# Second group of the convolution: tap products in interleaved pairs, added by eight reductions

### What does this kernel compute?

```python
def _attn_ref(x, weight_gen):            # x (4, 4096, 192), weight_gen (4, 4096, 8 heads, 7 taps)
    w = weight_gen - np.max(weight_gen, axis=-1, keepdims=True)
    w = np.exp(w)
    w = w / (np.sum(w, axis=-1, keepdims=True) + 1e-09)
    x_pad = ...                          # 6 zero rows ahead of each sequence
    x_unf = x_pad[:, idx, :].reshape(B, S, K, H, group)      # K = 7, H = 8, group = 24
    return np.einsum('bshk,bskhg->bshg', w, x_unf).reshape(B, S, D)

def _moe_ref(x, w_in, w_out):            # x (16384, 192), w_in (192, 2048), w_out (2048, 192)
    h = x @ w_in
    g = np.where(h >= 1, h, np.where(h <= -1, 0.0, (h + 1) ** 2 / 4))
    return g @ w_out
```

### What does the change do?

Each tap product of the second group gets a place of its own in a new tile, `second_taps`, which keeps products 2j and 2j + 1 in neighbouring words (so a product is written with a step of two words). VectorE no longer adds product by product. It sums four values per element by a reduction over two pairs, a quarter of the steps at a time: four early pieces over the products 0 to 3, after the tiles 3 to 6, written to the free eighth place, and four late pieces over products 4 to 6 and the early sum, after the tiles 7 to 10, written to `conv[1]`. The waits of GpSimd for VectorE go. GpSimd's order of work changes: four products, three splits, three products, then the other splits. The first softmax maximum of the next pair moves from tile 8 to tile 13, and `shift` and the last `out_low` move.

```diff
@@ -27,7 +27,8 @@
                9: ("out", 3)}
 
 
-SECOND_SUMS_AFTER = {4: (1, 2), 7: (3, 4), 10: (5, 6)}
+SECOND_SUMS_AFTER = {3: (0, 0), 4: (0, 1), 5: (0, 2), 6: (0, 3), 7: (1, 0), 8: (1, 1), 9: (1, 2), 10: (1, 3)}
+EARLY_TAPS = 4
 
 WARM_PRODUCTS = (16, 4)
 W_CHUNKS = 4
@@ -41,7 +42,7 @@
 MAIN = 32
 
 SOFTMAX_AFTER = {2: ("max",), 7: ("sum", "inverse")}
-FIRST_SOFTMAX_AFTER = ({8: ("max",), 15: ("sum", "inverse")}, {2: ("max",), 10: ("sum", "inverse")})
+FIRST_SOFTMAX_AFTER = ({13: ("max",), 15: ("sum", "inverse")}, {2: ("max",), 10: ("sum", "inverse")})
 EXP_AFTER, FIRST_EXP_AFTER = 7, (14, 10)
 EPS = 1e-9
 
@@ -98,6 +99,7 @@
 
         conv = [sb(f"conv{b}", [P, STEP, CH]) for b in range(2)]
         tap = [sb(f"tap{b}", [P, STEP, CH]) for b in range(3)]
+        second_taps = sb("second_taps", [P, (K + 1) // 2, STEP, CH, 2])
 
 
         rest_parts = sb("rest_parts", [P, STEP, 2 * REST], F32R)
@@ -156,7 +158,8 @@
         first_main_turned = sem("first_main_turned")
         first_xt_high_done = sem("first_xt_high_done")
         second_tap_made = sem("second_tap_made")
-        second_tap_added = sem("second_tap_added")
+        second_early_summed = sem("second_early_summed")
+        second_piece_summed = sem("second_piece_summed")
         first_tap_summed = sem("first_tap_summed")
         first_conv_done = sem("first_conv_done")
         hidden_done = sem("hidden_done")
@@ -415,7 +418,7 @@
                                     ).then_inc(conv_done, 1)
 
         def second_place(k):
-            return conv[1] if k == 0 else tap[(k - 1) % 3]
+            return second_taps[:, k // 2, :, :, k % 2]
 
         def convolve_second(pool):
 
@@ -426,21 +429,17 @@
 
             pool.wait_ge(x_loaded[1], 16 * QUADS)
             pool.wait_ge(taps_ready, 2)
-            pool.wait_ge(first_conv_done, 1)
-            taps(0, 4)
+            taps(0, EARLY_TAPS)
             out_low(pool, nc.gpsimd, 1).then_inc(out_low_done, 1)
             in_low(pool, nc.gpsimd, 4).then_inc(in_low_done, 1)
             in_low(pool, nc.gpsimd, 5).then_inc(in_low_done, 1)
-
-            pool.wait_ge(second_tap_added, 2)
-            taps(4, 5)
-            out_low(pool, nc.gpsimd, 2).then_inc(out_low_done, 1)
-
-            pool.wait_ge(second_tap_added, 4)
-            nc.gpsimd.memset(x_in[0][:, 0:PAD, :], 0.0).then_inc(x_padded, 1)
+            taps(EARLY_TAPS, K)
             in_low(pool, nc.gpsimd, 6).then_inc(in_low_done, 1)
             in_low(pool, nc.gpsimd, 7).then_inc(in_low_done, 1)
-            taps(5, K)
+            out_low(pool, nc.gpsimd, 2).then_inc(out_low_done, 1)
+            pool.wait_ge(first_conv_done, 1)
+            nc.gpsimd.memset(x_in[0][:, 0:PAD, :], 0.0).then_inc(x_padded, 1)
+            out_low(pool, nc.gpsimd, W_CHUNKS - 1).then_inc(out_low_done, 1)
 
         def wait_rest_low(eng, pair, b):
 
@@ -532,12 +531,11 @@
             def lows(pair, b):
                 wait(pool, rest_high_done, pair, 2, b + 1)
                 rest_low(nc.gpsimd, b).then_inc(rest_low_done, 1)
-                if is_second(pair, b):
-                    shift(pool, nc.gpsimd, *after(pair, b))
-                    out_low(pool, nc.gpsimd, W_CHUNKS - 1).then_inc(out_low_done, 1)
                 wait(pool, xt_high_done, pair, 2, b + 1)
                 wait(pool, hidden_done, pair, 2 * NT, NT * (b - 1))
                 main_low(nc.gpsimd, b).then_inc(xt_low_done, 1)
+                if is_second(pair, b):
+                    shift(pool, nc.gpsimd, *after(pair, b))
 
             def late_taps():
 
@@ -740,17 +738,19 @@
                 nc.vector.transpose(columns(main_turn, pair, b), by_block(conv[b][:, :, 0:MAIN])
                                     ).then_inc(main_turned, 1)
 
-            def second_sum(k):
-
-                if k in (1, 2):
-                    dve.wait_ge(in_low_done, 6)
-                elif k in (3, 4):
-                    dve.wait_ge(out_low_done, 3)
-                dve.wait_ge(second_tap_made, K if k > 4 else k + 1)
-                if k > 1:
-                    dve.wait_ge(second_tap_added, k - 1)
-                nc.vector.tensor_tensor(conv[1][:], conv[1][:], second_place(k)[:], ALU.add
-                                        ).then_inc(conv_done if k == K - 1 else second_tap_added, 1)
+            def second_sum(late, piece):
+
+                steps = slice(piece * STEP // 4, (piece + 1) * STEP // 4)
+                pairs = slice(2, 4) if late else slice(0, 2)
+                to = conv[1][:, steps, :] if late else second_place(K)[:, steps, :]
+                dve.wait_ge(second_tap_made, K if late else EARLY_TAPS)
+                if late:
+                    dve.wait_ge(second_early_summed, piece + 1)
+                if late and piece == 3:
+                    dve.wait_ge(second_piece_summed, 3)
+                done = second_early_summed if not late else (conv_done if piece == 3 else second_piece_summed)
+                nc.vector.tensor_reduce(to, second_taps[:, pairs, steps, :, :].rearrange("p k t c i -> p t c k i"),
+                                        AX.XY, ALU.add).then_inc(done, 1)
 
             def turn_rest(pair, b):
                 wait_rest_low(dve, pair, b)
@@ -830,8 +830,7 @@
                             sum_outputs(*before(pair, b))
                         gate(pair, b, n)
                         if b == 0 and is_first(pair) and n in SECOND_SUMS_AFTER:
-                            for k in SECOND_SUMS_AFTER[n]:
-                                second_sum(k)
+                            second_sum(*SECOND_SUMS_AFTER[n])
                         if not is_last(pair):
                             steps = FIRST_SOFTMAX_AFTER[b] if is_first(pair) else SOFTMAX_AFTER
                             for step in steps.get(n, ()):
```

### What does the profiler show before the change?

The page is one execution under the profiler, slowest core; times in us unless marked ns, Lnnn a source line. Parts: engine busy times, 40 slices in busy tenths (PEclk is TensorE's granted clock), DMA queues, the critical chain, the costliest instruction groups (busy, mean ns, idle before and its releaser), DMA issues.

```text
span 1200.3 us, 21363 instructions
## 1 busy us (share of the span) xinstructions
PE 1189.5 (99%) x6720; PEld 1071.1 (89%) x6720; DVE 802.8 (67%) x1337; ACT 900.7 (75%) x1776; POOL 776.3 (65%) x546
## 2 busy tenths in 40 slices
PE   8999999999999999999999999999999999999998
PEld 7889989899999999999889899999999999998888
DVE  6867666666666666666666666666666666666665
ACT  6777777777777777777777777777777777777775
POOL 7598667755678655776556776557765567766500
PEclk9999999999999999999999999999999999999999
DMA  8202122220222201222102222012221022220000
GB/s 170 40 12 60 19 44 44 44 43 0 44 44 44 44 24 20 44 44 44 38 5 44 44 44 44 23 21 44 44 44 37 7 44 44 44 44 22 1 36 14
DMA packets 172248, 45.33 MB, mean 38 GB/s; under 512 B 161221, under 2 KB 163653, under 8 KB 172229
## 3 DMA queue, kind: packets, MB, share of 16 engines
q1 hardware_dynamic: 167284, 44.29, 17.3%
q10 hardware_dynamic: 4944, 0.80, 0.5%
HBM read 24.62 MB, written 12.58 MB: 31 GB/s over the span
## 4 chain that ended last, share of the span: by engine, by line
PE 94%; DVE 2%; POOL 1%; ACT 1%; issue 0%; DMA 0%; ACTq 0%; DVEq 0%; POOLq 0%
PE slot L875 48%; PE acc L901 46%; POOL tap L385 1%; DVE gate_low L719 0%; DVE conv L752 0%; DVE slot L713 0%; DMA x_in<-in_x 0%; ACT gate_high L600 0%; DVE tap L385 0%; POOL in_rest_low L511 0%; POOL in_main_low L511 0%; POOL out_parts L517 0%; ACT square L595 0%; POOL conv L385 0%; ACT half_relu L589 0%
## 5 line engine op out<-in xcount | busy, mean ns | idle before, releaser
L901 PE MATMUL acc<-out_parts,gate_high 128*128 128x384 f32 x2048 | 612.1, 355 | 1.2 <-DVE out_sb L769 1.2
L719 DVE TENSOR_TENSOR gate_low<-slot,gate_high 128x512 fp32r<-128x512 f32 x512 | 353.9, 691 | 382.0 <-ACT gate_high L600 382.0
L901 PE MATMUL acc<-out_parts,gate_low 128*128 128x192 f32 x2048 | 512.8, 250 | 0.0
L589 ACT ACTIVATE half_relu<-slot 128x512 f32<-128x512 f32 x512 | 308.3, 602 | 249.3 <-PE slot L875 242.4
L901 PEld LDWEIGHTS acc<-out_parts,gate_high 128*128 128x128 f32 x2048 | 384.2, 188 | 31.2 <-DVE out_sb L769 8.5
L901 PEld LDWEIGHTS acc<-out_parts,gate_low 128*128 128x128 f32 x2048 | 389.5, 190 | 18.4
L713 DVE SCALAR_TENSOR_TENSOR slot<-slot,square 128x512 f32<-128x512 f32 x512 | 353.4, 690 | 0.8 <-ACT square L595 0.8
L600 ACT ACTIVATE gate_high<-slot 128x512 fp32r<-128x512 f32 x512 | 304.1, 594 | 30.2 <-DVE slot L713 29.4
L595 ACT ACTIVATE square<-half_relu 128x512 f32<-128x512 f32 x512 | 324.7, 634 | 0.0
L385 POOL TENSOR_TENSOR tap<-x_in,tap_w 128x768 f32<-128x768 f32 x186 | 288.1, 1557 | 2.2 <-DVE conv L752 2.2
L413 POOL TENSOR_TENSOR conv<-conv,tap 128x768 f32<-128x768 f32 x120 | 222.9, 1858 | 0.0
(11 more groups left out here) (69 smaller groups left out, 532.4 us busy)
## 6 DMA issues: line engine op xcount, KB each, us to landing
x_in<-in_x SPq DMA_DIRECT2D x122, 132.0 KB, 3.0
out<-out_sb SPq DMA_DIRECT2D x31, 384.0 KB, 2.9
xt_rest<-rest_turn SPq DMA_DIRECT2D x30, 256.0 KB, 2.3
gen_in<-in_weight_gen SPq DMA_DIRECT2D x122, 28.0 KB, 2.2
out_raw<-in_moe_w_out SPq DMA_DIRECT2D x4, 384.0 KB, 4.7
in_main<-in_moe_w_in SPq DMA_DIRECT2D x8, 64.0 KB, 3.7
in_main<-in_moe_w_in SPq DMA_DIRECT2D x4, 128.0 KB, 4.3
in_rest<-in_moe_w_in SPq DMA_DIRECT2D x4, 128.0 KB, 4.3
```

The costliest lines, as they stand in the source:

```text
L589: nc.scalar.activation(half_relu[n % 2][:], tile_slot(n)[:], ACT.Relu, scale=0.5, bias=0.5).then_inc(relu_done, 1)
L719: nc.vector.tensor_tensor(gate_low[GATE_AT[n]][:], tile_slot(n)[:], gate_high[GATE_AT[n]][:].bitcast(F32), ALU.subtract).then_inc(gate_low ...
L901: ins = nc.tensor.matmul(dst, stationary, moving, start=(n == 0 and j == 0), stop=(n == NT - 1 and j == 1))
```

### How fast was the old version?

| what | value |
|---|---|
| median of 3 runs | 1202.32 us (1202.2 to 1202.43) |
| the profiled execution, its own time | 1202.09 us |
| its span in the profile | 1200.3 us |
| PE busy | 1189.5 us (99%) |
| ACT busy | 900.7 us (75%) |
| DVE busy | 802.8 us (67%) |
| POOL busy | 776.3 us (65%) |
| share of PE in the chain that ended last | 94% |
| granted TensorE clock | 1.00 of full speed |

### Did it help?

The kernel needs nearly the same time, 0.32% less.

| kernel | median | runs |
|---|---|---|
| before | 1202.21 us (1202.05 to 1202.43) | 7 |
| after | 1198.32 us (1198.12 to 1198.72) | 7 |

The ratio is 0.9968, with a 95% interval of 0.9956 to 0.9979: 3.9 us faster. The profiled execution took 1198.72 us, its span is 1196.9 us.

What follows compares the result with a forecast made beforehand. TensorE bounds from about 63 us; only its 3.8 us of first-group waiting can be won. Sums cost VectorE 5.8 us, pieces 2.4 us, so it gains 3.4 us and nearly all waiting goes: 1198.8 us, 3.5 us faster, range 1197.3 to 1201.4 us.

Steps and rivals of the forecast that it cites:

- 3.8 us of waiting: TensorE's waits in the first group: 2.6 us for gate_low and 1.2 us for evicted outputs; nearly all should go.
- 5.8 us: VectorE's delay from the sums before: some 7.8 us of adds and waits, less 0.67 us hidden per pair.
- 0.97 us: Estimated VectorE time of a 768-value piece, from a 256-value reduction at 0.416 us and a 768 add at 1.0 us.
- 0.3 us a piece, 2.4 us in all: What eight pieces add to VectorE's time, each standing in its own idle gap of 0.67 us.
- 3.4 us: VectorE's predicted gain in the first group, with its tile staying below TensorE's pace.
- GpSimd is in time: Four products of 1.55 us before the first piece, all seven with three splits before the fifth: just in time.
- The fear of 0.25 us more per product: GpSimd writing every other word may cost this; the fifth piece would wait about 1 us, partly felt by TensorE.
- the case in which strided writes or interleaved reads run at half rate: Strongest way to the other side: VectorE waits or works 5 us longer than thought, time about 1204.5 us.
- the 1.16 us wait for the weight splits: VectorE's waiting for GpSimd at the sums, counted with 0.55 us more in the 7.8 us the sums cost.

### Why was the prediction right, and what it left out?

The prediction was 1198.8 us, in a range of 1197.3 to 1201.4 us; measured were 1198.32 us, against 1202.21 us before. The main cause: in the first group TensorE no longer waits for VectorE. These waits fell from 3.8 us (2.6 us for `gate_low`, 1.2 us for the evicted outputs) to 0.5 us, and from 20 to 65 us TensorE started 249 products where it had started 227. It takes four things together, each of which loses the gain or most of it when undone alone: the sums stand one piece to a tile (in two bunches 1202.83 us), they read one input (adds of two SBUF inputs at the same places 1207.83 us), that input lies in neighbouring words (the values 768 words apart 1202.41 us), and GpSimd makes the last three products without waiting for the early sum (with that wait 1201.24 us).

- **What bounds the kernel: right; how much could be won: near, partly by luck.** TensorE bounds from about 63 us on, and only its waits in the first group could be won. With sums cut to a quarter the time was 1198.29 us, the same as after the change, so this gain is spent to the end. The prediction counted 3.8 us of waiting and gave 3.5 us of gain; measured were 3.9 us. Of the 3.8 us, 0.5 us is a wait at the first full tile that the sums have no part in and that is still there, so 3.3 us could be won in what it counted. The other 0.6 us of the gain must lie in gaps too short for the list of waits: by the count, 22 products more are some 3.9 us (an estimate, at 2.29 us for a tile of 13 products). So one part was counted that could not be won and one that could was not, and the two nearly cancel.
- **What the sums cost before: right.** The prediction had 5.8 us. From the start of the gate to the next `gate_low` the three pairs of adds took 3.82, 2.56 and 3.17 us, where a tile without sums takes 1.35 us: 9.55 - 4.05 = 5.5 us.
- **What a piece costs: its duration right, its net price too high.** Estimated were 0.97 us, measured 0.94 us. Net of the idle gap the prediction took 0.3 us a piece, 2.4 us in all; over the eight pieces the same stretches sum to 11.78 us, less 8 x 1.35 us = 10.80 us, which is 1.0 us. Busy times of neighbouring instructions overlap at their ends, so that 0.94 us nearly fits into a gap shown as 0.67 us. So VectorE gained some 4.5 us and not 3.4 us. It did not matter, since TensorE had become the limit by then.
- **What the layout is worth: feared from the wrong side.** The estimate of a piece came from a reduction over neighbouring values, and the prediction named the reading of interleaved words as a danger. It is their absence that costs: with the four values 768 words apart a piece took 1.56 us, a tile with a piece 2.69 us against TensorE's 2.29 us, and the gain was zero. The page "SBUF — State Buffer" of the Trainium skill, section "Door 1: The DMA port swizzle (why `[64,N]` ≈ `[32,N]`)", tells of 16-byte lines that need two hits each for full rate; the trace agrees with it: two neighbouring words to a pair ran at 0.94 us, four neighbouring words at 0.94 us, single words at 1.56 us. How long a line is, these runs do not show.
- **GpSimd is in time: right.** Strided products took 1.52 us each, and the last ended 0.9 us ahead of the fifth piece. The fear of 0.25 us more per product did not come true. Nor did the case in which strided writes or interleaved reads run at half rate; its 1204.5 us also does not follow from the prediction's own terms, as 5 us on top of 1198.8 us are 1203.8 us. When GpSimd was made to wait for the early sum, the fifth piece waited 3.46 us and the time was 1201.24 us.
- **Why GpSimd had been held at all: the gap in the reasoning.** The prediction took the 1.16 us wait for the weight splits as plain loss, and GpSimd's freedom as free. Neither is so. An add with two inputs in SBUF, beside a busy GpSimd, took 6.63 us instead of 0.96 us, and ended 0.81 us after GpSimd fell idle; with GpSimd freed and the adds left in pairs the kernel took 1208.47 us. Taking away just VectorE's wait for the splits gave 1202.13 us against 1202.4 us, no difference that can be told, as the first pair then took 2.74 us instead of 2.05 us. In the kernel before, GpSimd was idle during each of the three pairs (from 29.26 to 31.43 us around the first, for instance): the waits had kept the two apart. The reduction has one input and took 0.94 us all eight times, seven of them beside GpSimd's products and splits, and so made the freedom usable. In this the prediction was lucky: the new form avoids a cost that it had not seen. The page "SBUF — State Buffer" of the Trainium skill, section "Who interferes with whom", says that a VectorE instruction with two SBUF inputs contends with a GpSimd instruction that reads SBUF, and that one with at most one SBUF input does not, outside the modes that use both of VectorE's port pairs; the traces agree with both (6.63 us for the add, 0.94 us for the reduction).
- **The moved maximum: no part of it.** Put back after tile 8, it left the time at 1198.26 us. The moves of `shift` and of the last `out_low` were not undone alone; the kernel with the sums in two bunches has both and gains nothing, so they do not suffice.

The adds themselves are no worse than reductions once GpSimd is out of the way: spread one to a tile and with the second half of GpSimd's weight splits cut to narrow strips, they took 0.94 to 0.95 us from 33 us on, and the kernel 1198.41 us. Still open is when a blocked add gets in. With adds spread and GpSimd working fully, 8 of 11 runs took 1200.4 to 1201.7 us and 3 took about 1207 us (6.3 us more for the same program); only the first kind was profiled.

### What carries over to other kernels?

Before you free an engine from a wait, ask what else the wait kept apart: look at the durations of the instructions that will now run side by side, above all VectorE's with two inputs in SBUF next to GpSimd's. Cut the side work of the engine that is late into pieces not much longer than its idle gap and place one to a gap: here 0.94 us in a gap of 0.67 us cost 0.1 us, 1.56 us lost the whole gain, and in two bunches the same work lost 4.5 us. Do not take a list of waits for the whole loss; count the work done in a stretch as well. If a reduction's values come from several producers, have them written next to each other, since the writer paid next to nothing for a step of two words and the reader 0.6 us a piece without it.

### What did the hardware show beyond that?

- GpSimd can keep VectorE out over several instructions in a row: with one add of two inputs in place of each reduction, the first add took 8.55 us and spanned five of GpSimd's and part of a sixth, while with the adds spread one to a tile adds and splits took turns and those that collided lost about 0.5 to 1.1 us each. How it is decided who goes next, no run shows.
- A long stop costs TensorE more than the stop. After 5.65 us of waiting in the kernel with free GpSimd and paired adds, its products ran at a granted clock of 0.50 (1.2 GHz) from 36.55 to about 39.3 us (each line: stretch, its length, busy us and number of instructions of PE, PEld, DVE, ACT and POOL, granted clock, DMA share, GB/s):

```profile
28.00:31.00 3.00, 2.90 (x18) 2.45 (x16) 3.00 (x2) 2.34 (x4) 3.00 (x4) 1.00 0.00 0
31.00:36.50 5.50, 0.00 (x0) 0.00 (x0) 5.40 (x4) 0.00 (x0) 3.02 (x3) 0.96 0.00 0
36.50:38.00 1.50, 1.45 (x4) 1.16 (x5) 0.84 (x2) 0.87 (x2) 0.00 (x0) 0.50 0.00 0
38.00:40.00 2.00, 2.00 (x10) 1.81 (x9) 1.29 (x3) 2.00 (x5) 1.16 (x1) 0.64 0.00 0
```

  A product of 128x512 took 0.63 us there instead of 0.40 us. In the kernel with adds of two inputs in place of the reductions the granted clock after a wait of 6.79 us was 0.50 too. The waits of up to 1.24 us in the kernel before left it at 1.00.
